# Attention on four partition groups per block of 64 queries, eight phases in each MLP unit

## The chip, the cores and the metric

The kernel runs on one core of a Trainium2 chip. The metric is the device time of one execution in microseconds (us), the median of three. The core has five engines that run their own instruction streams and meet at semaphores: TensorE (PE; weight loads are PEld), VectorE (DVE), ScalarE (ACT), GpSimd (POOL) and SyncE (SP), which issues the transfers. A product in fp32 shows as two records on PE, each with its weight load.

## The reference

Four batches of 576 tokens go through attention, a wide MLP and a mixture of experts with soft slots. Cut to what matters:

```python
# attention: batch 4, heads 8, seq 576, head_dim 64, blocks of 64 tokens
scores = q @ k.T / 8                       # per head, 576 x 576
mask = block_i >= block_j                  # a query sees its own block of 64 and all before
attn = softmax(where(mask, scores, -1e9))
x = (attn @ v) as (2304, 512)              # tokens x (heads * head_dim)

# MLP: 512 -> 2048 -> 512
h = x @ w_in
g = where(h >= 1, h, where(h <= -1, 0, (h + 1) ** 2 / 4))
y = g @ w_out

# 8 experts of 4 slots, 512 -> 1024 -> 512
logits = y @ phi
slot_in = softmax(logits, over tokens).T @ y
slot_out[e] = relu(slot_in[e] @ w1[e]) @ w2[e]
out = softmax(logits, over slots) @ slot_out
```

The work is fp32. The MLP's products are made of three in a faster format: each operand is split in a high and a low part (`x_hi`, `x_lo`, `w_hi`, `w_lo`, `g_hi`, `g_lo`).

## The kernel before

**Attention** goes by 16 pairs of heads (two heads' q and k lie on 64 partitions each) and in three *phases* for each pair, 48 in all. A phase takes some tiles of 128 queries: type r0 the tiles 0 and 2, r1 tile 1 and the last 64 queries of both heads, r2 tile 3 (`GROUPS`, line 156). Its steps, each written as a small function of one engine's program:

- PE `scores` (496): queries times keys, as 64x64 tiles, four side by side. In a tile of 128 queries the first 64 must not see the last 64 keys; a product of two constant tiles, the *veil* (505), puts a large negative number there.
- DVE `maxima` (937), ACT `exps` (804) with the row's sum as a by-product, DVE `inverses` of the sums (945, 947), POOL `normalise` (1165), which scales the probabilities.
- PE `transposes` (550): probabilities turned by products with the identity, up to four 128x128 tiles into a PSUM bank (a *fill*); ACT (816) and DVE (954) copy the fills to `prob_t`.
- PE `times_v` (569): v times the turned probabilities gives x transposed; ACT `copy_x` (828 to 834) takes the high part, DVE `split_x` (964 to 972) the rest.

**The MLP** runs in 6 units of 384 tokens and 16 steps, a step for 128 of the 2048 columns. `first(i)` (592 to 594) gives h in PSUM bank 7; ACT `gate` (845), DVE `gate` (980, 983), ACT `split_g` (852) and DVE `split_g` (989) make g; two steps later `second` (612 to 614) adds to y in banks 4 to 6. In unit 0 the weights are split as well: ACT `split_w` (839) and POOL `split_w_lo` (1170). The *side work* of a unit is done during the next one: y is turned back to token order (`turn_y`, 629), logits, their exponentials and the slots' sums. Behind the last unit are the experts, whose weights come by DMA (`load_expert`), and the outputs.

**Order.** Nothing is planned at run time. All engines walk over the same *ticks*; tables say what is done in a tick, and the functions of one tick stand in a fixed order in each program. An even tick from `M0` on holds a `first`, an odd one a `second`. Before that are the ticks of `PRO_PHASES` = 12 phases, one a tick. The next 12 phases are spaced 7/3 ticks, the others 8/3 (`SC`). A unit holds 32 ticks. PSUM banks are dealt out in the same walk: `hold` gives a user its banks, `before[key]` is what must be drained from them first; scores have banks 0 and 1 in the MLP, and fills, products with v and side work take turns in banks 2 and 3, one bank each.

## Time and profile before

| | |
|---|---|
| three runs | 708.45, 709.77, 710.73 us, median 709.77 |
| profiled execution | 709.41 us, its span 708.1 |
| busy share of the span | PE 92%, PEld 73%, DVE 49%, ACT 39%, POOL 19% |
| chain that ended last | PE 75%, DVE 6%, ACT 5%, DMA 3%, issue 3% |
| first product of MLP units 0 to 5 at | 61.71, 183.81, 262.76, 377.97, 486.54, 558.08 us |
| end of the MLP, of the span | 633.87, 708.09 us |

The span runs from the first to the last instruction; the time holds some 1.3 us more. "Busy" of PE has pipelined matmuls with modelled ends, so a busy PE is not one at its peak. The chain is followed back from the last instruction, at each step to what released it. The stages lie one behind another: attention alone, six units with or without attention beside them, the tail of experts.

### The profile page before, as it was taken

To read this page: it belongs to the slowest core of one execution; us is meant where nothing else is said; L and a number is where in the kernel's file an instruction comes from. 1 tells how busy PE (TensorE), PEld (TensorE's weight loads), DVE (VectorE), ACT (ScalarE), POOL (GpSimd) and SP (SyncE) were. 2 spreads that over 40 slices of the span, in tenths; PEclk is the share of its full clock that TensorE was granted. 3 is DMA by queue.
4 is the path that set the end of the run, shared out by engine and by line. 5 is a ranking of instruction groups with operands and counts; after the bars stand their busy time and mean duration, and the time that the engine had idled before them with its cause. 6 is when DMAs were issued, how large, how long until landed. Compare 5 with 4: busy or idle time off the path is not lost.

```text
span 708.1 us, 12319 instructions
## 1 busy us (share of the span) xinstructions
PE 652.5 (92%) x4714; PEld 518.8 (73%) x4714; DVE 344.9 (49%) x742; ACT 273.9 (39%) x689; POOL 136.3 (19%) x217
## 2 busy tenths in 40 slices
PE   5786889988999999999999999999999999996975
PEld 3565777877888888787888777888888988972322
DVE  4565665554444456455554556543443435334214
ACT  4566555533332245344443544432322232230103
POOL 2455555456000012211121121210000000000000
PEclk9999999998999999999999999999999999997997
DMA  7552214435813343113325202225723545689967
GB/s 276 180 181 61 93 42 159 140 106 183 281 34 118 120 151 138 35 68 103 111 71 218 77 1 78 77 103 178 297 80 139 198 179 185 256 311 395 382 254 267
DMA packets 30138, 112.01 MB, mean 158 GB/s; under 512 B 3968, under 2 KB 4992, under 8 KB 28800
## 3 DMA queue, kind: packets, MB, share of 16 engines
q1 hardware_dynamic: 30080, 111.23, 43.2%
q8 instruction: 38, 0.62, 0.4%
q14 instruction: 20, 0.16, 0.1%
HBM read 98.11 MB, written 13.11 MB: 157 GB/s over the span
## 4 chain that ended last, share of the span: by engine, by line
PE 75%; DVE 6%; ACT 5%; DMA 3%; issue 3%; SPq 2%; POOL 0%; DVEq 0%; ACTq 0%
PE banks L612 9%; PE banks L592 9%; PE banks L594 9%; PE banks L593 9%; PE banks L613 9%; PE banks L614 9%; PE banks L569 5%; PE banks L496 5%; PE banks L550 4%; ACT prob L804 2%; PE banks L683 2%; DMA w_sb<-w 2%; DVE stats L937 2%; DVE g_full L980 2%; PE banks L629 1%
## 5 line engine op out<-in xcount | busy, mean ns | idle before, releaser
L980 DVE SCALAR_TENSOR_TENSOR g_full<-g_a 128x384 f32<-128x384 f32 x96 | 67.7, 706 | 149.7 <-ACT g_a L845 149.6
L1165 POOL TENSOR_SCALAR prob<-prob,inv 128x384 f32<-128x384 f32 (+2 forms) x144 | 81.0, 580 | 301.4 <-DVE inv L947 301.4
L592 PE MATMUL banks<-x_hi,w_hi 128*128 128x384 f32 x384 | 135.8, 354 | 1.0 <-issue 1.0
L594 PE MATMUL banks<-x_hi,w_lo 128*128 128x384 f32 x384 | 130.0, 339 | 0.0
L593 PE MATMUL banks<-x_lo,w_hi 128*128 128x384 f32 x384 | 129.6, 337 | 0.0
L612 PE MATMUL banks<-w_hi,g_hi 128*128 128x512 f32 x288 | 118.1, 410 | 0.0
L845 ACT ACTIVATE g_a<-banks,small 128x384 f32<-128x384 f32 x96 | 55.9, 582 | 152.0 <-PE banks L594 151.8
L614 PE MATMUL banks<-w_hi,g_lo 128*128 128x512 f32 x288 | 113.9, 395 | 0.0
L613 PE MATMUL banks<-w_lo,g_hi 128*128 128x512 f32 x288 | 113.8, 395 | 0.0
L804 ACT ACTIVATE prob<-banks,stats 128x384 f32<-128x384 f32 (+2 forms) x144 | 77.7, 549 | 79.2 <-DVE stats L937 77.5
L937 DVE TENSOR_REDUCE stats<-banks 128x1 f32<-128x384 f32 (+2 forms) x144 | 66.0, 514 | 85.7 <-PE banks L505 64.7
L852 ACT ACTIVATE g_hi<-g_full 128x384 fp32r<-128x384 f32 x96 | 50.7, 528 | 94.2 <-DVE g_full L983 94.1
L592 PEld LDWEIGHTS banks<-x_hi,w_hi 128*128 128x128 f32 x384 | 72.7, 189 | 9.9 <-issue 6.7
L593 PEld LDWEIGHTS banks<-x_lo,w_hi 128*128 128x128 f32 x384 | 72.8, 189 | 2.5
L496 PE MATMUL banks<-qk_sb 64*64 64x320 f32 (+7 forms) x640 | 62.6, 428 | 11.7 <-POOL qk_sb L1157 6.2
L594 PEld LDWEIGHTS banks<-x_hi,w_lo 128*128 128x128 f32 x384 | 72.6, 189 | 0.0
L989 DVE SCALAR_TENSOR_TENSOR g_lo<-g_full,g_hi 128x384 fp32r<-128x384 f32 x96 | 56.6, 590 | 31.8 <-ACT g_hi L852 29.8
L550 PE MATMUL banks<-ident,prob 128*128 128x128 f32 (+1 forms) x400 | 57.1, 277 | 12.5 <-POOL prob L1165 5.0
L612 PEld LDWEIGHTS banks<-w_hi,g_hi 128*128 128x128 f32 x288 | 54.6, 190 | 17.3 <-issue 7.2
L614 PEld LDWEIGHTS banks<-w_hi,g_lo 128*128 128x128 f32 x288 | 54.3, 189 | 12.1
L550 PEld LDWEIGHTS banks<-ident,prob 128*128 128x128 f32 (+1 forms) x400 | 45.4, 140 | 21.8 <-issue 11.5
L569 PE MATMUL banks<-prob_t,v_sb 128*64 128x128 f32 (+2 forms) x896 | 55.6, 270 | 6.0 <-ACT prob_t L816 5.3
(108 smaller groups left out, 633.1 us busy)
## 6 DMA issues: line engine op xcount, KB each, us to landing
w_lo<-w_scr SPq DMA_DIRECT2D x40, 512.0 KB, 3.2
w_hi<-w_scr SPq DMA_DIRECT2D x40, 512.0 KB, 4.2
w_sb<-w SPq DMA_DIRECT2D x10, 2048.0 KB, 9.2
w_sb<-w SPq DMA_DIRECT2D x22, 512.0 KB, 11.8
qk_sb<-qk SPq DMA_DIRECT2D x16, 576.0 KB, 4.5
w_raw<-w_mlp SPq DMA_DIRECT2D x16, 512.0 KB, 5.6
out<-o_sb SPq DMA_DIRECT2D x18, 256.0 KB, 3.0
v_sb<-v_main SPq DMA_DIRECT2D x16, 256.0 KB, 3.4
```

The source lines that it names most:

```text
L496: mm = pe.matmul(flat[to, q0 + k0:q0 + k1], query, sb[rows, S + k0:S + k1], start=True, stop=True, skip_group_check=True)
L550: mm = pe.transpose(bank[0:keys, b, P * k:P * k + P], prob[a % 2][:, o:o + keys], ident[:])
L569: mm = pe.matmul(bank[64 * hd:64 * hd + 64, b, c:c + w], v_sb[p % 2][:, kb, hd, :], prob_t[a % 2][:, src:src + w], start=(kb == 0), stop=( ...
L592: pe.matmul(o, wh, xh, start=(c == 0), stop=False)
L593: pe.matmul(o, wh, xl, start=False, stop=False)
L594: mm = pe.matmul(o, wl, xh, start=False, stop=(c == DC - 1))
L612: pe.matmul(o, gh, wh, start=(f == 0), stop=False)
L613: pe.matmul(o, gh, wl, start=False, stop=False)
L614: mm = pe.matmul(o, gl, wh, start=False, stop=(f == FF - 1))
L804: act.activation(prob[a % 2][:, c:c + w], flat[:, q0:q0 + w], ACT.Exp, bias=stats[:, a % 2, n:n + 1], scale=1.0, accum_out=rsum[:, a % 2, ...
L980: dve.scalar_tensor_tensor(out=g, in0=w, scalar=0.5, in1=w, op0=ALU.min, op1=ALU.mult).then_inc(s_gv, 1)
L1165: pool.tensor_scalar(v, v, inv[:, b, n:n + 1], 1.0, ALU.mult, ALU.mult).then_inc(s_norm, 1)
```

## The change

Scores, exps and products with v now go by blocks of 64 queries: each phase is one of three types with two, five and two blocks, and each has 480 columns of probabilities for each head. One block of both heads fills the 128 partitions as four groups of 32: the query's half (first or second 32) by the key's parity (even or odd group of 32 keys). A query's row thus lies on two partitions, 32 apart. Its maximum and its sum are put together from both: four DVE instructions carry the maxima of one group to its partner (`other`), and a product on PE with a constant matrix `twin` adds the sums (`totals`). No block sees keys that it must not, so there are no veils. The probabilities are turned on DVE by transposes of 32x32 tiles from SBUF to SBUF (`turn`), for which the groups are laid out; the PE transposes and the copies of their fills are gone. Products with v run on quarters of the array, 64 partitions by 64 columns, for one half of the queries each. `copy_x` and `split_x` are one instruction each.

`PRO_PHASES` is 8, and `M0` = 11. Each of MLP units 0 to 4 has eight phases, whose scores lie at ticks -2, 1, 5, 9, 13, 16, 20 and 24 of the unit; unit 5 has none. The phases are put in another order, by *visits* of a pair: r0 and r1 of pairs 0 to 3 before the MLP, in unit 0 four r2 and then four r1, in unit 1 four times r0, r2, in unit 2 four times r0, r1, in unit 3 as in unit 0, in unit 4 as in unit 1. The two heads' exps are in two ticks in the MLP, the totals two ticks behind the scores, `turn` three, products with v four. v comes by one transfer a visit in a new layout; three quarters of w2 are loaded early, for two.

```diff
+        BLOCKS = [(5, 8), (0, 1, 2, 3, 4), (6, 7)]
+        keys_of = lambda b: 32 * (b + 1)
-        PRO_PHASES = 12
-        M0 = PRO_PHASES + 2
+        PRO_PHASES = 8
+        M0 = PRO_PHASES + 3
...
+            u, k = divmod(a - PRO_PHASES, 8)
+            SC.append(a if a < PRO_PHASES else M0 + 2 * FF * u - 2 + 15 * k // 4)
+        early = lambda a: a < PRO_PHASES
+        total_at = {SC[a] + (1 if early(a) else 2): a for a in range(PHASES)}
+        turn_at = {SC[a] + (2 if early(a) else 3): a for a in range(PHASES)}
+        PV = [SC[a] + (3 if early(a) else 4) for a in range(PHASES)]
+                exps_at.setdefault(SC[a] + (hd if SC[a] >= M0 else 0), []).append((a, hd))
...
             if t in pv_at:
-                hold_next(("pv", pv_at[t]), turning)
+                b0 = 4 if t < M0 and pv_at[t] % 2 else 2
+                hold(("pv", pv_at[t]), [b0, b0 + 1])
...
             def scores(a):
+                for n, b in enumerate(BLOCKS[r]):
+                    for group in range(4):
+                        half, odd = divmod(group, 2)
+                        for hd in range(2):
+                            rows, c0 = slice(64 * hd, 64 * hd + 64), COL[r][n]
+                            to = bank[32 * group:32 * group + 32, bank_of["scores", a, hd], c0:c0 + keys_of(b)]
+                            keys = sb[rows, 1, 0:64 * (b + 1)].rearrange("p (j a n) -> p j a n", a=2, n=32)
+                            query = sb[rows, 0, 64 * b + 32 * half:64 * b + 32 * half + 32]
+                            mm = pe.matmul(to.rearrange("p (j n) -> p j n", n=32), query, keys[:, :, odd, :],
+                                           start=True, stop=True, skip_group_check=True)
+            def totals(a):
+                pe.wait_ge(s_exp, ALL_EXPED(a))
...
+                pe.matmul(bank[:, bank_of["total", a], 0:2 * nb].rearrange("p (h n) -> p h n", h=2), twin[:],
+                          rsum[:, a % 2, :, 0:nb], start=True, stop=True).then_inc(s_total, 1)
             def times_v(a):
+                pe.wait_ge(s_pt, MOVED[a])
+                for j in range(top + 1):
+                    n0 = sum(b < j for b in BLOCKS[r])
+                    src = slice(32 * (ROW[r] * j + n0), 32 * (ROW[r] * j + nb))
+                    for half in range(2):
+                        rows = slice(64 * half, 64 * half + 64)
+                        for hd in range(2):
+                            mm = pe.matmul(bank[64 * hd:64 * hd + 64, b0 + half, 32 * n0:32 * nb],
+                                           v_sb[w % N_V][rows, j, hd, :], prob_t[a % 2][rows, hd, src],
+                                           start=(j == 0), stop=(j == top), skip_group_check=True)
...
             def maxima(a):
+                for n, b in enumerate(BLOCKS[r]):
+                    dve.tensor_reduce(own[:, s, :, n], bank[:, b0:b0 + 2, COL[r][n]:COL[r][n] + keys_of(b)], AX.X,
+                                      ALU.max, negate=True).then_inc(s_own, 1)
+                dve.wait_ge(s_own, OWN[a])
+                for g in range(4):
+                    src = own[32 * (g ^ 1):32 * (g ^ 1) + 32, s, :, 0:nb]
+                    dve.tensor_tensor(other[32 * g:32 * g + 32, s, :, 0:nb], src, src, ALU.min).then_inc(s_other, 1)
+                dve.wait_ge(s_other, OTHER(a))
...
+                dve.tensor_tensor(shift[:, s, :, 0:nb], own[:, s, :, 0:nb], other[:, s, :, 0:nb],
+                                  ALU.min).then_inc(s_shift, 1)
+            def turn(a):
+                dve.wait_ge(s_norm, ALL_NORMED(a))
...
+                for n, b in enumerate(BLOCKS[r]):
+                    src = prob[s][:, :, COL[r][n]:COL[r][n] + keys_of(b)].rearrange("p h (j n) -> p h j n", n=32)
+                    dst = prob_t[s][:].rearrange("p h (j n) -> p h j n", n=32)
+                    dve.transpose(dst[:, :, n:n + ROW[r] * b + 1:ROW[r], :], src).then_inc(s_pt, 1)
...
              for t in range(TICKS):
+                if t in turn_at:
+                    turn(turn_at[t])
                 if t in scores_at:
                     maxima(scores_at[t])
                 if 0 <= i < MLP_STEPS and not odd:
                     gate(i)
                 if 0 <= i < MLP_STEPS and odd:
                     split_g(i)
+                if t in total_at:
+                    inverses(total_at[t])
...
                 if t in pv_at:
                     split_x(pv_at[t])
...
             def normalise(a):
+                for hd in range(2):
+                    for n, b in enumerate(BLOCKS[r]):
+                        v_ = prob[s][:, hd, COL[r][n]:COL[r][n] + keys_of(b)]
+                        pool.tensor_scalar(v_, v_, inv[:, s, hd, n:n + 1], 1.0, ALU.mult, ALU.mult).then_inc(s_norm, 1)
...
-            for e, q in W2_EARLY:
-                load_expert(EXPERTS + e, q)
+                if t == PV[PHASES - 1] + 14:
+                    load_expert(EXPERTS + 2, 0)
+                    load_expert(EXPERTS + 3, 0)
+            load_expert(EXPERTS + 2, 1)
```

The order on DVE in the MLP, one phase and its neighbours; before (`prob_t` copies at 954, `stats` the maxima):

```order
L945 TENSOR_SCALAR inv<-rsum 128x3 [waits s_norm,s_exp]
L947 RECIPROCAL inv<-inv 128x3 [waits s_inv]
L954 COPY prob_t_112<-banks 128x512 [waits s_pv,s_turn]
L980 SCALAR_TENSOR_TENSOR g_full<-g_a 128x384 [waits s_y,s_ga]
L983 SCALAR_TENSOR_TENSOR g_full<-g_a,g_full 128x384 [waits s_gv]
L937 TENSOR_REDUCE stats<-banks 128x1 [waits s_exp,s_scores]
L937 TENSOR_REDUCE stats<-banks 128x1
L989 SCALAR_TENSOR_TENSOR g_lo<-g_full,g_hi 128x384 [waits s_ghi]
L954 COPY prob_t_113<-banks 128x512 [waits s_pv,s_turn]
```

After, in unit 1 (`own`, `other`, `shift` are the maxima's steps, `prob_t` the transposed probabilities, `g_full` and `g_lo` the MLP's gate and split):

```order
L905 TENSOR_SCALAR inv<-banks 128x2x2 [waits s_norm,s_total]
L909 RECIPROCAL inv<-inv 128x2x2 [waits s_inv]
L919 STREAM_TRANSPOSE prob_t_116<-prob_114 128x2x6x32 [waits s_pv,s_norm]
L919 STREAM_TRANSPOSE prob_t_116<-prob_114 128x2x9x32
L888 TENSOR_REDUCE own<-banks 128x2 [waits s_scores]
L888 TENSOR_REDUCE own<-banks 128x2
L893 TENSOR_TENSOR other<-own 32x2x2 [waits s_own]
L893 TENSOR_TENSOR other<-own 32x2x2 x3
L897 TENSOR_TENSOR shift<-own,other 128x2x2 [waits s_exp,s_other]
L941 SCALAR_TENSOR_TENSOR g_lo<-g_full,g_hi 128x384 [waits s_ghi]
L932 SCALAR_TENSOR_TENSOR g_full<-g_a 128x384 [waits s_y,s_ga]
L935 SCALAR_TENSOR_TENSOR g_full<-g_a,g_full 128x384 [waits s_gv]
```

The transposes stand ahead of the next maxima and wait for POOL (`s_norm`) and for the products with v two phases back (`s_pv`); before, the copy of a fill stood there and waited for PE (`s_turn`). The inverses stand just ahead of them here, with a gate or a `split_g` before.

The order on PE where side work follows products with v; before, in unit 2 (`qk_sb`: scores, `veil`, `prob_t`: products with v, `y_tok`: `turn_y`):

```order
L496 MATMUL banks<-qk_sb_107 64x448 [waits s_exp]
L496 MATMUL banks<-qk_sb_107 64x512
L496 MATMUL banks<-qk_sb_107 64x448
L496 MATMUL banks<-qk_sb_107 64x512
L505 MATMUL banks<-veil 64x64 x2
L569 MATMUL banks<-prob_t_113,v_sb_115 64x256 [waits s_pt_v,s_pt_a,s_v1]
L569 MATMUL banks<-prob_t_113,v_sb_115 64x256
L569 MATMUL banks<-prob_t_113,v_sb_115 64x128 x4
L629 MATMUL banks<-ident,y_tok 128x128 [waits s_pt_v,s_ytok_a]
L629 MATMUL banks<-ident,y_tok 128x128 x3
```

After, in unit 1, the same place:

```order
L594 MATMUL banks<-w_hi_75,g_hi 128x512 [waits s_ytok_a]
L595 MATMUL banks<-w_lo_74,g_hi 128x512
L596 MATMUL banks<-w_hi_75,g_lo 128x512
L521 MATMUL banks<-qk_sb_110 32x192 [waits s_exp,s_scaled]
L521 MATMUL banks<-qk_sb_110 32x192 x7
L521 MATMUL banks<-qk_sb_110 32x288 x8
L551 MATMUL banks<-prob_t_117,v_sb_112 64x64 [waits s_inv,s_xlo,s_pt]
L551 MATMUL banks<-prob_t_117,v_sb_112 64x64 x27
L551 MATMUL banks<-prob_t_117,v_sb_112 64x32 x4
L611 MATMUL banks<-ident,y_tok 128x128 [waits s_xlo,s_ytok_a]
L611 MATMUL banks<-ident,y_tok 128x128 x3
L574 MATMUL banks<-x_hi,w_hi_84 128x384 [waits s_ga,s_w3]
```

`turn_y` waited for the DVE copy of a fill (`s_pt_v`); it now waits for the split of x of the phase just multiplied with v (`s_xlo`), whose banks it takes over.

## Rows read from the trace of the kernel before

**Rows 1.** One window a row: its length, then busy us and instructions of each engine, clock, DMA share, GB/s
```profile
0.00:61.71 61.71, 43.69 (x557) 31.58 (x557) 36.46 (x103) 35.52 (x115) 30.37 (x53) 1.00 0.55 195
61.71:183.81 122.10, 109.97 (x858) 90.89 (x859) 69.47 (x130) 57.90 (x143) 60.67 (x86) 0.96 0.36 117
558.08:633.87 75.79, 75.79 (x388) 66.10 (x387) 31.73 (x60) 22.30 (x42) 0.00 (x0) 1.00 0.64 233
633.87:708.09 74.22, 53.63 (x351) 20.63 (x349) 23.09 (x43) 12.96 (x24) 0.00 (x0) 0.85 0.83 322
335.88:390.05 54.17, 54.17 (x444) 45.03 (x443) 29.14 (x69) 24.03 (x69) 11.65 (x20) 1.00 0.36 131
604.50:625.44 20.94, 20.94 (x107) 18.97 (x106) 8.38 (x15) 5.55 (x11) 0.00 (x0) 1.00 0.70 250
```

**Rows 2.** The same windows view for line 592 alone, the first product of `first`
```profile
335.88:390.05 54.17, 11.34 (x33) 6.00 (x32) 1.00 0.36 131
604.50:625.44 20.94, 6.74 (x21) 3.76 (x20) 1.00 0.70 250
```

**Rows 3.** PE timeline before the MLP: start, length, engine, line, operation, tiles, count
```profile
36.30 1.09 PE L496 MATMUL banks<-qk_sb 64*64 64x448 f32 x8
37.10 0.29 PE L505 MATMUL banks<-veil 64*64 64x64 f32 x4
37.32 1.28 PE L550 MATMUL banks<-ident,prob 128*128 128x128 f32 x8
38.52 1.09 PE L569 MATMUL banks<-prob_t,v_sb 128*64 128x128 f32 x16
```

**Rows 4.** DVE groups by line and form: busy us, mean ns, idle before
```profile
L983 DVE SCALAR_TENSOR_TENSOR g_full<-g_a,g_full 128x384 f32<-128x384 f32 x96 | 53.6, 558 | 3.3
L937 DVE TENSOR_REDUCE stats<-banks 128x1 f32<-128x512 f32 x32 | 20.6, 685 | 28.7 <-PE banks L505 28.7
L937 DVE TENSOR_REDUCE stats<-banks 128x1 f32<-128x128 f32 x32 | 9.0, 281 | 0.0
L1129 DVE CAST c<-l_tok 128x576 fp32r<-128x576 f32 x2 | 0.8, 452 | 0.0
```

**Rows 5.** DVE timeline, small instructions at the kernel's start
```profile
0.82 0.11 DVE L1050 MEMSET veil<- 128x64 f32 x1 [0.82 <-PEq L1236]
0.90 0.11 DVE L1051 MEMSET veil<- 128x64 f32 x1
```

**Rows 6.** DVE timeline, the two inverses of one phase
```profile
337.47 0.16 DVE L945 TENSOR_SCALAR inv<-rsum 128x4 f32<-128x4 f32 x1
337.67 0.18 DVE L947 RECIPROCAL inv<-inv 128x4 f32<-128x4 f32 x1
```

**Rows 7.** ACT timeline, exps one behind the other
```profile
9.03 0.58 ACT L804 ACTIVATE prob<-banks,stats 128x384 f32<-128x384 f32 x1 [7.01 <-DVE stats L937]
9.60 0.36 ACT L804 ACTIVATE prob<-banks,stats 128x128 f32<-128x128 f32 x1
9.94 0.58 ACT L804 ACTIVATE prob<-banks,stats 128x384 f32<-128x384 f32 x1
```

**Rows 8.** ACT groups by line and form
```profile
L845 ACT ACTIVATE g_a<-banks,small 128x384 f32<-128x384 f32 x96 | 55.9, 582 | 152.0 <-PE banks L594 151.8
L839 ACT ACTIVATE w_hi<-w_raw 128x1024 fp32r<-128x1024 f32 x16 | 17.0, 1060 | 3.6 <-DMA w_raw<-w_mlp 3.6
```

**Rows 9.** POOL groups by line and form, the normalising
```profile
L1165 POOL TENSOR_SCALAR prob<-prob,inv 128x512 f32<-128x512 f32 x32 | 24.2, 770 | 103.5 <-DVE inv L947 103.5
L1165 POOL TENSOR_SCALAR prob<-prob,inv 128x128 f32<-128x128 f32 x32 | 12.0, 375 | 0.0
```

**Rows 10.** PE timeline, side work behind products with v
```profile
292.87 0.63 PE L629 MATMUL banks<-ident,y_tok 128*128 128x128 f32 x4 [1.57 <-DVE prob_t L954]
```

**Rows 11.** Timeline of POOL and DVE in MLP unit 0
```profile
71.70 2.36 POOL L1170 TENSOR_TENSOR w_lo<-w_raw,w_hi 128x1024 fp32r<-128x1024 f32 x1
72.54 1.94 DVE L980 SCALAR_TENSOR_TENSOR g_full<-g_a 128x384 f32<-128x384 f32 x1 [1.97 <-ACT g_a L845]
```

More of the change, by code:

```diff
@@ L20, in counted, with counted_in, build @@
     return {key: n + 1 for n, key in enumerate(keys)}
-def build(nc, qk, v_main, v_tail, w_mlp, phi, w1, w2, out):
-    pairs, _, two_s = qk.shape
-    S = two_s // 2
-    D = v_main.shape[-1]
-    KB = -(-S // P)
+def counted_in(slots, step):
+    return [step * (slots[:n + 1].count(s)) for n, s in enumerate(slots)]
+def build(nc, qk, v, w_mlp, phi, w1, w2, out):
+    pairs, _, _, S = qk.shape
+    D = v.shape[-1]
     FF = w_mlp.shape[0]
@@ L540, in transposes @@
-            def transposes(a, i):
-                blocks, b = FILLS_OF[a % 3][i], bank_of["fill", a, i]
-                pe.wait_ge(s_norm, max(NORMED[a, hd, t] for hd, t, _ in blocks))
-                if a == 0 and i == 0:
-                    pe.wait_ge(s_diag, DIAG_IDENT)
-                for key in before["fill", a, i]:
-                    pe.wait_ge(*drained(key))
-                for k, (hd, t, kb) in enumerate(blocks):
-                    keys = P if kb < 4 else 64
-                    o = PROB_AT[a % 3][hd, t] + P * kb
-                    mm = pe.transpose(bank[0:keys, b, P * k:P * k + P], prob[a % 2][:, o:o + keys], ident[:])
-                mm.then_inc(s_turn, 1)
@@ L735, in pe_program @@
                         second(i - LAG)
-                if t < M0 and t in scores_at:
+                if t in scores_at:
                     scores(scores_at[t])
-                for a, i in fills_at.get(t, []):
-                    transposes(a, i)
-                if t >= M0 and t in scores_at:
-                    scores(scores_at[t])
+                if t in total_at:
+                    totals(total_at[t])
                 if t in pv_at:
@@ L886, in act_program @@
                         split_g(i)
[L887 to L893 removed]
+                for a, hd in exps_at.get(t, []):
+                    exps(a, hd)
                 if t in pv_at:
@@ L1069, in dve_program @@
                     split_g(i)
[L1070 to L1074 removed]
+                if t in total_at:
+                    inverses(total_at[t])
                 if t in pv_at:
```

437 lines of the change are left out of this document (169 added, 268 removed).

## The prediction

> **What bounds the kernel now.** I read the busy table by stages first, then the counts of single lines in two of its stretches, then the timelines. In the MLP the bound is PE: it is busy for 20.94 of 20.94 us at the end and for all of the 54.17 us from 335.88 on [rows 1]. The first stretch holds 5 MLP steps and no attention, for line 592 makes four products in each step and about 20 of its products lie there; the second holds 8 steps (32 products) [rows 2] and six attention phases. So one step costs PE 20.94/5 = 4.19 us (a `first` and a `second`, 2.1 each) and one attention phase (54.17 - 8 x 4.19)/6 = 3.44 us. The last unit takes 75.79 us [rows 1]; its 16 `first` and 18 `second` are 17 x 4.19 = 71.2, so the side work of one unit (turning y, logits, slots) is 4.6. Before the MLP there are 61.71 us of attention alone, behind it a tail of 74.22 us in which the DMA engines are 0.83 busy: transfers bound that part [rows 1].
>
> **PE gets less work.** Four products side by side of 448 and 512 columns take 0.80 us (36.30 to 37.10, mean 480 columns) [rows 3]. The changed scores pass 480 columns for each phase and head whatever its type, on eight tiles side by side: 0.80. Its products with v pass 480 columns on four tiles: 0.80. With the total (0.2) and some 0.2 of start and end for each of three groups I get 2.5 us a phase, for 3.44. What goes: the PE transposes (from 37.32 to 38.52, 1.2 us for one fill [rows 3]) and the veils. A phase now gets four ticks, that is two steps: PE needs 2 x 4.19 + 2.5 = 10.9 us for them. If PE alone counted, this were a gain of 48 x 0.94 = 45 us.
>
> **The other engines get a longer chain.** What was a copy out of PSUM beside other work is now a loop through VectorE's order: a phase's maxima cannot start before the transposes of the phase before, for both stand in DVE's queue, and the transposes wait there for POOL's normalising. I follow one phase of two blocks (r0, r2) inside the MLP from the end of its scores, with 0.05 for a hand-over:
> - Maxima: line 937 takes 0.281 for 128 elements and 0.685 for 512 [rows 4], 0.00105 an element; both heads in one instruction make 384 + 576 elements, 1.30. Four exchanges of 32 partitions: no row shows one. Independent small instructions start 0.08 apart [rows 5], dependent ones 0.20 [rows 6]; these four wait for nothing among themselves, so I take 4 x 0.08, then 0.20 for the shift. Together 1.85; the upper end is +0.48.
> - Exps of the first head: starts 0.57 apart for 384 columns and 0.34 for 128 [rows 7], so 0.39 + 0.48 = 0.87 for 192 and 288; then the copy of x, 0.3 (as for 128 columns). 3.1 so far. ACT's gate 0.58 [rows 8]; 3.7.
> - DVE's gate is two instructions of 0.558 [rows 4], 1.14; 4.9. ACT splits g, 0.58 for the same size; DVE splits it, 0.56; 6.1. These stand in front of the inverses.
> - Inverses 0.20 + 0.18 [rows 6]; 6.5. (The second head's exps and the total fit beside this.)
> - POOL: 0.375 for 128 and 0.770 for 512 [rows 9], so four instructions of 192 and 288 take 1.95; I take 1.9. DVE waits: nothing behind the transposes may pass. 8.5.
> - Transposes: no row shows one. Reading SBUF and writing it, 576 elements took 0.452 [rows 4], so 960 take 0.75 at the least; at DVE's PSUM rate of 0.00105 with two starts 1.21; twice that, 2.4, were the price if reading and writing each took a pass. I take 1.21, the rate that most rows on DVE have; 9.75.
> - The next gate stands before the next maxima, 1.14: **10.9 us**, just what PE needs.
>
> In a phase of five blocks (r1) the maxima take 2.05, the exps 5 x 0.31 = 1.6 for each head, and POOL ten instructions of 0.28 to 0.41, 3.4 by duration, 3.3 taken; the second head's exps now come last before the total. 2.05 + 1.65 + 0.35 + 0.6 + 1.65 = 6.3 to the total; split of g by ACT and DVE 1.2, inverses 0.4, POOL 3.35, transposes 1.45, gate 1.15: **13.9 us**. PE idles 3.0 us in each, and MLP units 0, 2 and 3 hold four each.
>
> VectorE has a rule of this in the Trainium skill ("VectorE: DVE Perf Modes", Two Vector instructions with no wait between them): an instruction whose operand starts in another group of 32 partitions than the one before is held until the earlier ones have finished. By it the four exchanges would not overlap; at the 0.20 of [rows 6] each phase were 0.48 longer and the time 733 + 48 x 0.48 = 756. No row of before has such a pair, so the rule stays out of the sum.
>
> **Side work meets the new banks.** Now a phase's products with v fill banks 2 and 3, the two that the side work takes its bank from. `turn_y` stands directly behind the products with v of the same tick and waits until x is copied and split out of them; ACT copies it only behind the exps of the phase just scored. In before this place already idles PE 1.57 us for another copy (292.87) [rows 10]. Now: 1.85 + 0.05 + 0.87 + 0.3 + 0.05 + 0.25 for the split is 3.4 behind the scores, less 1.0 of PE's products with v: 2.4 to 2.5, and the later `part` waits alike. 5 us in each of units 1 to 4, added to the loops since ACT's gate is late by as much.
>
> **Unit 0** has the split of w besides: 1.06 on ACT [rows 8], in the loop of four phases, 4; and POOL's 2.36 us w_lo, beside which a DVE gate of 0.56 took 1.94 [rows 11]: 1.4 for each collision, 16 of them, none to all on the loop (0 to 22), I take 8.
>
> **Before the MLP** DVE makes in one tick the maxima, the inverses of the phase before and, behind POOL, its transposes: 1.85 + 0.4 + 1.9 + 1.25 = 5.45 around r0 and 2.05 + 0.4 + 3.3 + 1.45 = 7.3 around r1 with the hand-overs, 12.8 a pair. The first exp comes at 9.03 [rows 7], then 0.5 later; its inverses end near 12.4. Three pairs to 50.8; then 3.6 to the inverses of phase 7, 3.3 POOL, 1.4 transposes, maxima, exps and both halves of x 4.5: `first` starts at 63.6 instead of 61.71, though four phases fewer lie before it.
>
> **Tail.** One more quarter of w2 (512 KB) is early and one comes sooner; at 322 GB/s [rows 1] that is 1.6 to 3.3, taken 2.4: 71.8. If transfers hide it anyway, 74.2.
>
> **The sum.** A unit is 8 x 4 ticks. Units 1 and 4: 8 x 10.9 = 87, 2 for the two phases that have but three ticks (PE 8.8, DVE about 9.9), side work 4.6, waits 5: 98.6. Units 2 and 3: 4 x 10.9 + 4 x 13.9 = 99, waits 5, 2 of the side work beside idle PE: 106. Unit 0: 99 + 4 + 8 = 111 (before 122.10). Unit 5 stays 75.8. 63.6 + 111 + 2 x 98.6 + 2 x 106 + 75.8 + 71.8 = 731.4, and 1.3 around the span as in the profiled run (709.41 for 708.1; its median of three 709.77): **733 us**.
>
> **Rivals.**
> - *PE stays the bound (faster).* If the loops lie below 10.9, the units are 87 + 4.6, unit 0 about 91, the start 60: 60 + 91 + 4 x 91.6 + 75.8 + 71.8 + 1.3 = 666, and 686 with the waits of the side work. For it: PE is 48 x 0.94 lighter, and each engine alone has room, DVE about 8 us of work in 10.9. Against: DVE waits inside its order. The point is an r1 loop of 11.9: 12 of them carry the 24 us to 709. POOL's ten instructions, if they overlap, or cheap transposes (0.75), go half the way. 0.33.
> - *Transposes at 2.4.* 1.2 more in each of 40 to 48 loops: 780 to 790. For it: nothing but the unknown; 0.07.
> - *Small products.* The scores and products with v are about 107 records in a phase for some 30. Eight records took 0.80 here [rows 3], bounded by their columns; at 0.035 each a phase were 3.7 on PE, 1.2 over, in the 36 phases at PE's pace: 775. 0.06. In the Trainium skill ("TensorE: Matmul & The Clock Gate", Back-to-back issue gap) starts are never nearer than about 25 ns; 107 of these and the total are 2.9, and the sum were 733 + 36 x 0.4 = 747.
> - *The exchange is even.* The longer loops in r1 take back just PE's saving: 707 to 712, 0.06.
>
> **How the numbers follow.** The forecast's own range is 714 to 756 (w_lo 0 to 22, exchanges to +0.48, tail), with 0.48. Slower by over 0.3%, about what a measurement of this kernel can tell from no change, is 0.48 + 0.07 + 0.06 = 0.61; within it 0.06; faster 0.33. Some 2 in 10 may lie outside, on both ends: 680 to 770.
>
> **What would show it.** DVE's idle time should stand before the transposes, with POOL's normalising as releaser, over 1.9 us in r0 and r2 and 3.3 in r1. PE's idle should stand at the totals of r1 phases (exps as releaser) and at `turn_y` and `part` (the split of x). Units 2 and 3 should be some 7 us longer than 1 and 4, and the start about as long as before. PE's phase should be 2.5; an r1 loop near 11 or PE busy throughout units 1 to 4 says that I was wrong, a transpose of over 1 us for one block that I was wrong the other way.

## The result, and the profile after

The changed kernel takes 793.73 us (median of four, 791.53 to 794.14), the kernel before on the same chip 710.25: 1.116 times the time (95% interval 1.112 to 1.121). It is slower, as forecast, but by 83 us where the sum said 23, and above the range. The windows view of the changed kernel, one row for each stage (its length, busy us and instructions of PE, PEld, DVE, ACT, POOL, then clock, the share of TensorE's full speed that was granted, DMA share, GB/s), answers to [rows 1]:

```profile
0.00:69.38 69.38, 34.86 (x944) 26.56 (x945) 35.40 (x136) 28.74 (x132) 28.39 (x69) 0.75 0.58 180
69.38:200.54 131.16, 101.03 (x1198) 84.87 (x1199) 73.71 (x165) 49.66 (x157) 64.14 (x114) 0.85 0.44 138
200.54:305.45 104.91, 95.38 (x1184) 79.04 (x1183) 58.71 (x154) 37.01 (x111) 16.94 (x36) 0.97 0.40 138
305.45:425.28 119.83, 102.57 (x1280) 85.08 (x1279) 61.37 (x179) 42.95 (x160) 21.91 (x60) 0.91 0.32 105
425.28:541.93 116.65, 97.83 (x1248) 81.53 (x1247) 61.49 (x179) 42.95 (x160) 23.60 (x64) 0.96 0.41 132
541.93:646.22 104.29, 94.11 (x1153) 78.58 (x1151) 58.71 (x150) 37.26 (x113) 15.65 (x34) 0.97 0.31 101
646.22:722.02 75.80, 75.80 (x388) 66.10 (x387) 31.74 (x60) 22.27 (x42) 0.00 (x0) 1.00 0.80 302
722.02:792.80 70.78, 52.11 (x352) 20.02 (x349) 22.99 (x43) 12.85 (x24) 0.00 (x0) 0.88 0.84 323
```

Unit 5 came as summed (75.8) and the tail a little shorter (70.8 for 71.8). PE, which was busy throughout two stretches of before [rows 1], now has gaps in every unit with attention: 30 us in unit 0, 10 in units 1 and 4, 17 to 19 in units 2 and 3. Against the sum: the start +5.8, unit 0 +20.2, units 1 and 4 together +12.0, units 2 and 3 +24.5, the tail -1.0.

The operations that no row of before had, as groups by line and form on DVE and POOL (busy, mean ns, idle before):

```profile
L893 DVE TENSOR_TENSOR other<-own 32x4 f32<-32x4 f32 x128 | 19.9, 156 | 4.1
L919 DVE STREAM_TRANSPOSE prob_t<-prob 128x512 f32<-128x512 f32 x16 | 10.7, 670 | 0.0
L1120 POOL TENSOR_SCALAR prob<-prob,inv 128x288 f32<-128x288 f32 x32 | 16.2, 507 | 0.0
L1120 POOL TENSOR_SCALAR prob<-prob,inv 128x32 f32<-128x32 f32 x32 | 9.4, 293 | 115.6 <-DVE inv L909 115.6
```

A transpose goes at the rate of a reduce (512 elements in 0.670 us; [rows 4] has 0.685), so the bound of 2.4 us is out. POOL's instructions lie near the line through [rows 9], by which these two would take 0.54 and 0.28.

The chain at a place where side work follows products with v, in unit 1 (timeline: start, length, engine, line; DVE and ACT, then the same stretch on PE):

```profile
219.12 1.23 DVE L888 TENSOR_REDUCE own<-banks 128x2 f32<-128x384 f32 x2 [0.43 <-PE banks L521]
220.38 0.71 DVE L893 TENSOR_TENSOR other<-own 32x4 f32<-32x4 f32 x4
221.13 0.16 DVE L897 TENSOR_TENSOR shift<-own,other 128x4 f32<-128x4 f32 x1
222.22 0.27 ACT L792 ACTIVATE x_hi<-banks 128x128 fp32r<-128x128 f32 x1
222.52 0.29 DVE L924 TENSOR_TENSOR x_lo<-banks,x_hi 128x128 fp32r<-128x128 f32 x1 [0.76 <-ACT x_hi L792]
```

```profile
218.94 1.14 PE L551 MATMUL banks<-prob_t,v_sb 64*64 64x64 f32 x64
222.96 1.08 PE L611 MATMUL banks<-ident,y_tok 128*128 128x128 f32 x4 [2.88 <-DVE x_lo L924]
223.69 0.67 PE L574 MATMUL banks<-x_hi,w_hi 128*128 128x384 f32 x1
225.12 0.52 PE L575 MATMUL banks<-x_lo,w_hi 128*128 128x384 f32 x1
```

The wait is the one that was forecast (x_lo, 2.88 us; [rows 10] had 1.57). Two things are not: the four exchanges take 0.75 to the shift, not 0.32, and behind the pause the same product of 384 columns takes 0.52 us, where it takes 0.33 to 0.35 otherwise. The `first` that begins at 223.69 lasts 3.99 us, not 2.2. The granted clock of three short windows, before, in and behind this `first` (columns as above), shows why:

```profile
215.00:219.00 4.00, 4.00 (x51) 2.85 (x50) 2.31 (x5) 0.85 (x2) 2.03 (x5) 1.00 0.34 136
223.70:227.40 3.70, 3.70 (x14) 3.70 (x13) 0.00 (x0) 0.60 (x1) 0.00 (x0) 0.50 0.04 9
229.00:233.00 4.00, 4.00 (x24) 3.65 (x23) 1.55 (x5) 1.89 (x5) 1.35 (x4) 1.00 0.00 0
```

It is 1.00 before the pause, 0.50 (1.2 of 2.4 GHz) in the 3.7 us behind it, and 1.00 again; PE had been idle for 2.88 us shortly before it fell.

Each phase has one `shift`. The time from the end of one to the end of the next, worked out from the trace, shows phase by phase where the sum holds. Phases are numbered from 0. A row gives the ticks to the next phase and, as "sum", what the prediction gave such a phase without side work; for six ticks it has no figure of its own, and 15 is PE's work in them (3 x 4.19 + 2.5).

```
phase, type   unit ticks  sum   after  side   fill   norm1  best3
16 r0         1    3       9.9   9.68   9.66   9.66   8.38   7.50
17 r2         1    4      10.9  10.92  10.94  10.85  11.11   9.71
18 r0 turn_y  1    4      10.9  17.79  12.88  14.91  16.56  12.05
19 r2 part    1    4      10.9  15.20  13.85  15.11  16.71  12.88
25 r1         2    4      13.9  13.92  13.19  14.87  12.36  10.93
26 r0 turn_y  2    4      10.9  17.21  13.55  15.59  17.21  12.21
27 r1 part    2    4      13.9  19.63  16.73  17.87  18.35  13.65
31 r1 last    2    6       15   21.05  21.00  19.65  17.34  17.34
39 r1 last    3    6       15   19.69  19.64  19.64  17.50  16.70
15 r1 last    0    6       15   24.02  23.98  25.65  19.53  18.38
```

The plain phases came out at 10.9 and 13.9, but not all of that is the loop. Of the plain phases of two blocks with four ticks, 22 and 30 (10.84 and 10.99 us) have PE busy all through, and phase 17 gets no shorter without POOL's normalising (norm1, 11.11): there the loop and PE's own 10.9 cannot be told apart. The loop shows in the phases with three ticks (9.68, and 8.38 in norm1) and in r1 (13.92, 12.36 in norm1, 10.95 in late_sc). That phase 25 hits 13.9 is in part luck. Its granted clock was 0.88; at 1.00 the same phase took 13.19 (side) and 13.22 (even). The misses are the phases with side work, the last phase of each unit, unit 0 as a whole, and the start.

### The profile page after: what moved, and what is told of

Its sections match the earlier page's. It is cut to its first block, busy times and chain, and to the rows that moved or that the text cites. A ratio compares the mean times of both kernels' runs of the same rounds, so it can differ in the third digit from the quotient of the medians.

```text
span 792.8 us, 19026 instructions
## 1 busy us (share of the span) xinstructions
PE 653.7 (82%) x7738; PEld 521.8 (66%) x7738; DVE 404.1 (51%) x1061; ACT 273.7 (35%) x897; POOL 170.6 (22%) x377
## 4 chain that ended last, share of the span: by engine, by line
PE 45%; DVE 22%; ACT 9%; issue 7%; POOL 7%; DMA 2%; SPq 1%; ACTq 0%; DVEq 0%
POOL prob L1120 7%; PE banks L574 6%; PE banks L594 6%; ACT prob L782 6%; PE banks L576 6%; PE banks L575 6%; DVE own L888 6%; PE banks L595 5%; PE banks L596 5%; DVE g_full L932 4%; DVE prob_t L919 4%; PE banks L551 3%; PE banks L521 3%; DVE other L893 2%; PE banks L665 2%
## 5 line engine op out<-in xcount | busy, mean ns | idle before, releaser
L1120 POOL TENSOR_SCALAR prob<-prob,inv 128x128 f32<-128x128 f32 (+8 forms) x288 | 109.0, 401 | 412.7 <-DVE inv L909 412.7
L782 ACT ACTIVATE prob<-banks,shift 128x128 f32<-128x128 f32 (+8 forms) x288 | 110.1, 403 | 164.1 <-DVE shift L897 164.1
L574 PE MATMUL banks<-x_hi,w_hi 128*128 128x384 f32 x384 | 143.8, 375 | 3.2 <-issue 3.2
L576 PE MATMUL banks<-x_hi,w_lo 128*128 128x384 f32 x384 | 137.0, 357 | 0.0
L575 PE MATMUL banks<-x_lo,w_hi 128*128 128x384 f32 x384 | 136.8, 356 | 0.0
L919 DVE STREAM_TRANSPOSE prob_t<-prob 128x384 f32<-128x384 f32 (+8 forms) x144 | 62.3, 484 | 90.8 <-POOL prob L1120 90.6
L551 PE MATMUL banks<-prob_t,v_sb 64*64 64x64 f32 (+4 forms) x2816 | 60.7, 238 | 33.4 <-issue 13.8
L551 PEld LDWEIGHTS banks<-prob_t,v_sb 64*64 64x64 f32 x2816 | 55.8, 145 | 49.1 <-issue 38.9
L888 DVE TENSOR_REDUCE own<-banks 128x2 f32<-128x384 f32 (+8 forms) x144 | 61.1, 478 | 32.2 <-PE banks L521 32.1
L521 PE MATMUL banks<-qk_sb 64*32 64x96 f32 (+8 forms) x2304 | 60.6, 339 | 5.4 <-POOL qk_sb L1112 5.4
```

The lines of the kernel that those rows point to most:

```text
L551: mm = pe.matmul(bank[64 * hd:64 * hd + 64, b0 + half, 32 * n0:32 * nb], v_sb[w % N_V][rows, j, hd, :], prob_t[a % 2][rows, hd, src], star ...
L574: pe.matmul(o, wh, xh, start=(c == 0), stop=False)
L575: pe.matmul(o, wh, xl, start=False, stop=False)
L576: mm = pe.matmul(o, wl, xh, start=False, stop=(c == DC - 1))
L782: act.activation(prob[a % 2][:, hd, c0:c1], bank[:, bank_of["scores", a, hd], c0:c1], ACT.Exp, bias=shift[:, a % 2, hd, n:n + 1], scale=1. ...
L888: dve.tensor_reduce(own[:, s, :, n], bank[:, b0:b0 + 2, COL[r][n]:COL[r][n] + keys_of(b)], AX.X, ALU.max, negate=True).then_inc(s_own, 1)
```

## The experiments

All change the changed kernel unless said otherwise; times are medians, ratios go by the kernel before on the same chip.

**fill.** Unread products where PE pauses.

```diff
+            def fill(b, n):
+                for k in range(n):
+                    pe.matmul(bank[:, b, 128:256], ident[:], ident[:], start=True, stop=True, skip_group_check=True)
...
+                if a >= PRO_PHASES and PHASE[a][2] == 1:
+                    fill(bank_of["total", a], 8)
                 pe.wait_ge(s_exp, ALL_EXPED(a))
...
+                    pe.wait_ge(s_ga, FF * (u + 1) + 3)
+                    fill(7, 10)
                 for key in before["turn_y", u, j]:
```

> Products that nobody reads (identity by identity, 128 columns) are put in front of waits at which PE stood: eight before the totals of each r1 phase in the MLP, ten before the first turn_y and ten before part in units 1 to 4. All other work and its order stay. Theory (the clock): a pause of PE costs its own length and then again, because the granted clock behind it is half; with the pauses filled the products behind them run at the full clock, and the kernel gets faster though it does more: 794 us falls by 15 to 30, to 764 to 779, and the granted clock of units 2 and 3 rises from 0.91 and 0.96 towards 1.00. Rival (pauses cost their own length alone, the long products behind them have another reason): no gain, 794 to 805.

Measured: 781.94 us, 1.098 (1.091 to 1.105). 12 us less with more work, a little short of the forecast. The place of the rows above, on PE:

```profile
219.79 2.50 PE L527 MATMUL banks<-ident 128*128 128x128 f32 x20
222.65 0.66 PE L620 MATMUL banks<-ident,y_tok 128*128 128x128 f32 x4 [0.36 <-DVE x_lo L936]
223.06 0.42 PE L580 MATMUL banks<-x_hi,w_hi 128*128 128x384 f32 x1
223.84 0.35 PE L581 MATMUL banks<-x_lo,w_hi 128*128 128x384 f32 x1
```

The wait for x_lo ends at the same time, and the products behind it take 0.35, at a granted clock of 1.00:

```profile
223.00:227.00 4.00, 4.00 (x25) 3.75 (x24) 0.90 (x2) 2.14 (x7) 0.00 (x0) 1.00 0.12 28
```

The clock of units 1, 2 and 4 is 1.00 (0.97, 0.91, 0.97 without), and they are 3.1, 5.0 and 3.0 us shorter. Unit 3 is 1.5 longer: its phases 34 and 35 lose 1.5 and 1.7, but the filled r1 phases behind them grow (phase 36: 16.0 for 12.6). So a pause costs its length and then, in these units, 3 to 5 us of half clock. Runs without any filler show the same price: phase 18, with the same instructions, took 14.98 us at a granted clock of 1.00 (even), 16.28 at 0.90 (wlo0) and 17.79 at 0.81 (the changed kernel). Which pause the fall follows differs from run to run: in even it is `part`, not `turn_y` (phase 19 16.72), in wlo0 both (phase 19 16.75).

**fill2.** fill, and the same in unit 0 (totals of all phases, products with v).

```diff
+                if PRO_PHASES <= a < 2 * PRO_PHASES:
+                    fill(b0, 8)
                 pe.wait_ge(s_pt, MOVED[a])
```

> As run fill, and in unit 0 eight of the unread products also stand in front of the totals of all phases and of every product with v, where PE paused for 1 to 5 us. Theory (the half clock behind the pauses of unit 0, 0.85 mean there, costs some 14 us): unit 0 falls from 131 by 6 to 12 us, its clock rises above 0.95, and the time from 782 to 770 to 776. Rival (unit 0 is bound by DVE, POOL and ACT, and PE's clock costs nothing there): no gain, 780 to 790.

Measured: 786.14 us, 1.106 (1.101 to 1.111); unit 0 133.8 us at a clock of 0.93, for 131.2 at 0.85. The rival holds: phases 10 to 15 take the same to within 0.5 us (phase 12 14.82 at a clock of 0.77, 14.86 at 1.00), so there the chain of the other engines is the bound, and PE's clock costs nothing. Phases 8 and 9 grow by 1.0 and 1.2; whether the filler itself holds them up is not shown.

**side.** Side work away from the products with v.

```diff
-        turn_y_at = {side_base(u) + 5 + j: (u, j) for u in range(UNITS - 1) for j in range(NJ)}
-        part_at = {side_base(u) + 9: u for u in range(UNITS - 1)}
+        turn_y_at = {side_base(u) + 6 + j: (u, j) for u in range(UNITS - 1) for j in range(NJ)}
+        part_at = {side_base(u) + 10: u for u in range(UNITS - 1)}
...
```

> Only the ticks of the side work are moved: turn_y from 5, 6, 7 to 6, 7, 8, part from 9 to 10, logits from 11 to 12, turn_d from 14 to 15, slots from 16 to 18, so that turn_y and part no longer stand directly behind products with v whose banks they take. Theory: the eight waits of 2.95 us go (24 us) and with them the half clock behind them (up to 14): 794 falls by 24 to 36, to 758 to 770, units 1 to 4 each 6 to 9 us shorter. Rival (VectorE's loop is the bound in these units and PE's wait there is slack): less than 8 us, 786 to 794.

Measured: 764.95 us, 1.075 (1.069 to 1.081): 29 us less. Phases 18 and 26 lose 4.9 and 3.7 us. The wait at that place (PE, unit 1) is what is left of 2.88:

```profile
222.75 0.63 PE L611 MATMUL banks<-ident,y_tok 128*128 128x128 f32 x4 [0.59 <-DVE x_lo L924]
```

**norm1.** POOL's normalising cut to one instruction a phase.

```diff
-                for hd in range(2):
-                    for n, b in enumerate(BLOCKS[r]):
-                        v_ = prob[s][:, hd, COL[r][n]:COL[r][n] + keys_of(b)]
-                        pool.tensor_scalar(v_, v_, inv[:, s, hd, n:n + 1], 1.0, ALU.mult, ALU.mult).then_inc(s_norm, 1)
+                v_ = prob[s][:, 0, 0:32]
+                pool.tensor_scalar(v_, v_, inv[:, s, 0, 0:1], 1.0, ALU.mult, ALU.mult).then_inc(s_norm, 1)
...
```

> POOL normalises only 32 columns of each phase with one instruction; the rest of the normalising is left out, so the probabilities stay unscaled. Everything else stays. Theory (POOL's normalising stands whole in the loop that runs through VectorE's order): 1.5 us less in each r0 and r2 phase and 2.9 in each r1 phase wherever the loop binds: some 17 us before the MLP, 12 x 2.9 = 35 in the r1 phases of units 0, 2 and 3, and 15 to 20 of clock: 794 falls to 715 to 735. Units 1 and 4, bound by PE and the waits of the side work, stay within 3 us. Rival (POOL runs beside other work and another wait, the exps or the exchange, ends last): less than 20 us gained.

Measured: 741.92 us, 1.043 (1.036 to 1.049). 52 us less, somewhat short: units 0, 2 and 3 lose 18.1, 11.0 and 9.5, units 1 and 4 2.1 and 3.7, as the loop says; but the start loses 6.5, not 17: its phases 3 and 5 take 7.35 and 7.06 us with and without the normalising. There another wait stood behind POOL's. DVE before the MLP in the changed kernel:

```profile
39.88 0.18 DVE L909 RECIPROCAL inv<-inv 128x4 f32<-128x4 f32 x1
43.34 0.29 DVE L924 TENSOR_TENSOR x_lo<-banks,x_hi 128x128 fp32r<-128x128 f32 x1 [3.28 <-ACT x_hi L792]
43.55 1.23 DVE L919 STREAM_TRANSPOSE prob_t<-prob 128x384 f32<-128x384 f32 x2
```

The split of x waits 3.28 us for ACT, whose copy stands behind the ten exps of an r1 phase; the transposes behind it wait for POOL no more.

**exch1.** One instruction in place of the four exchanges.

```diff
-                for g in range(4):
-                    src = own[32 * (g ^ 1):32 * (g ^ 1) + 32, s, :, 0:nb]
-                    dve.tensor_tensor(other[32 * g:32 * g + 32, s, :, 0:nb], src, src, ALU.min).then_inc(s_other, 1)
+                src = own[:, s, :, 0:nb]
+                dve.tensor_tensor(other[:, s, :, 0:nb], src, src, ALU.min).then_inc(s_other, 4)
```

> In place of the four exchanges of maxima between groups of 32 partitions there is one instruction on all 128 partitions that copies a partition's own maximum: the partner's maximum is left out. Theory (the four exchanges stand in the loop at 0.19 each, as the trace has them, not at the 0.08 of the sum): 0.57 less in each phase where the loop binds, 24 of 48 phases and some more in part, and the clock: 794 falls by 14 to 30, to 764 to 780. Rival (they are hidden beside a longer wait): under 4 us.

Measured: 770.20 us, 1.084 (1.078 to 1.090). 23.5 us less, in every stage with attention: they are in the loop. Some of it is half clock that did not come (phase 18 took 14.50 at a clock of 1.00). In the sum they had 0.32 of the 0.75 that they take. The run takes away 0.56, so in proportion the other 0.43 stands for some 18 of these 23.5 us; this is an estimate, spread over all the phases, the disturbed ones too.

**wlo0.** Zeros in place of POOL's difference in unit 0.

```diff
-                pool.tensor_tensor(lo_slot[s][:], raw_slot[s][:], hi_slot[s][:].bitcast(F32),
-                                   ALU.subtract).then_inc(s_wlo, 1)
+                pool.memset(lo_slot[s][:].bitcast(F32), 0.0).then_inc(s_wlo, 1)
```

> In unit 0 POOL writes zeros as the low part of the weights, in place of the difference that reads two operands of 1024 columns (2.36 us each, 16 of them); the low part of the weights is left out of the products by that, all else stays. Theory (collisions of POOL's long instruction with VectorE's gate, and normalising that stands behind it, lengthen unit 0's loop): unit 0 falls from 131 to 110 to 120 us and the time by 11 to 22. Rival (unit 0 is long because of its loops and the half clock alone): under 4 us.

Measured: 775.31 us, 1.091 (1.086 to 1.097); unit 0 116.3 us for 131.2. What the zeros take away is this, on POOL and DVE in the changed kernel (as [rows 11]):

```profile
82.94 2.35 POOL L1125 TENSOR_TENSOR w_lo<-w_raw,w_hi 128x1024 fp32r<-128x1024 f32 x1 [5.13 <-ACT w_hi L797]
83.36 2.34 DVE L932 SCALAR_TENSOR_TENSOR g_full<-g_a 128x384 f32<-128x384 f32 x1 [2.01 <-ACT g_a L803]
```

POOL still writes its zeros for 0.95 us a step, and the gate no longer suffers. Its group in unit 0, in the changed kernel and in wlo0:

```profile
L932 DVE SCALAR_TENSOR_TENSOR g_full<-g_a 128x384 f32<-128x384 f32 x15 | 23.1, 1540 | 17.2 <-ACT g_a L803 17.2
L932 DVE SCALAR_TENSOR_TENSOR g_full<-g_a 128x384 f32<-128x384 f32 x15 | 8.3, 553 | 19.3 <-ACT g_a L803 19.3
```

The run takes away the collision and 1.4 us of POOL's own time a step at once; how the 14.9 us divide between them is not shown.

**even.** The split of the weights one tick later, in even ticks.

```diff
-        split_w_at = {M0 + 2 * f - 5: f for f in range(FF)}
+        split_w_at = {M0 + 2 * f - 4: f for f in range(FF)}
```

> The changed kernel with this one edit alone: the split of the weights in unit 0 in even ticks. Theory (the collision counts about as much as POOL's whole difference, whose replacement by zeros took 14.9 us off unit 0): unit 0 falls from 131 by 6 to 15 us, the rest stays, time 779 to 788. Rival (the collision only moves to other instructions): within 4 us of 794.

Measured: 785.77 us, 1.109 (1.104 to 1.113); unit 0 123.1, but the start is 2.6 longer (71.9), so that both together gain 5.6. In unit 0 the gate's mean falls from 1.54 us to 0.77, but the split of g rises from 0.74 to 1.68: these are the groups of the run even in unit 0.

```profile
L941 DVE SCALAR_TENSOR_TENSOR g_lo<-g_full,g_hi 128x384 fp32r<-128x384 f32 x15 | 25.2, 1678 | 9.1 <-ACT g_hi L810 9.1
L932 DVE SCALAR_TENSOR_TENSOR g_full<-g_a 128x384 f32<-128x384 f32 x15 | 11.6, 773 | 6.5 <-ACT g_a L803 6.5
```

So the collision moved to another instruction; it did not go. That fewer wait for this one, which would explain the gain, is argued and not shown.

**late.** The loop opened: transposes a tick later and behind the maxima.

```diff
-        turn_at = {SC[a] + (2 if early(a) else 3): a for a in range(PHASES)}
-        PV = [SC[a] + (3 if early(a) else 4) for a in range(PHASES)]
+        turn_at = {SC[a] + (2 if early(a) else 4): a for a in range(PHASES)}
+        PV = [SC[a] + (3 if early(a) else 5 + ((a - PRO_PHASES) % 4 == 0)) for a in range(PHASES)]
...
-                if t in turn_at:
-                    turn(turn_at[t])
                 if t in scores_at:
                     maxima(scores_at[t])
...
                     inverses(total_at[t])
+                if t in turn_at:
+                    turn(turn_at[t])
...
```

> The transposes go behind the maxima, gates, splits and inverses of their tick on VectorE, in the MLP one tick later as well; products with v are one tick later in the MLP (two for two of eight phases), the side work two ticks later. No work is added or left out. Theory (the loop maxima, exps, total, inverses, normalising, transposes, next maxima is what binds): the transposes are no longer ahead of the next maxima, POOL's time is hidden behind a tick of other work, and PE bounds the units: 59 + 105 + 4 x 92 + 76 + 71 + 1 = 680, 680 to 705. Rival (VectorE has too much work, or the exps end last whatever the order): 760 or more.

Measured: 788.87 us, 1.109 (1.103 to 1.115). Only 5 us: a miss. Unit 0 lost 8.6, but units 1 and 4 grew by 8.7 and 5.6. The wait went from DVE to PE, which now stood before 30 of the 40 groups of products with v in the MLP, 67 us in all (PE and DVE, unit 1):

```profile
278.66 1.04 PE L521 MATMUL banks<-qk_sb 64*32 64x224 f32 x32
282.97 1.23 DVE L919 STREAM_TRANSPOSE prob_t<-prob 128x384 f32<-128x384 f32 x2
284.31 2.00 PE L551 MATMUL banks<-prob_t,v_sb 64*64 64x64 f32 x72 [2.32 <-issue]
```

The profile names no releaser here ("issue"), but PE goes on 0.11 us behind the end of the transposes. Maxima, gate and transposes end 4.5 us behind the scores; PE is there 2.2 us behind them.

**late_sc.** late, with scores ahead of the `first` or `second` of their tick.

```diff
+                if t >= M0 and t in scores_at:
+                    scores(scores_at[t])
                 if t >= M0:
                     i, odd = divmod(t - M0, 2)
...
-                if t in scores_at:
+                if t < M0 and t in scores_at:
                     scores(scores_at[t])
```

> The kernel of run late, and besides in the MLP PE issues a phase's scores ahead of the first or second of their tick, not behind it. In run late the loop through POOL was open, but PE stood some 2.4 us in front of the products with v of nearly every phase (maxima, gate, transposes end 4.5 us after the scores, PE gets there 2.2 us after them). Theory (what costs is PE's place in the chain: each wait that ends last on PE, with the half clock behind it): with 2.1 us more between scores and products with v these waits shrink to 0.3, PE is busy through units 1 to 4 at 92 to 95 us each, and the time is 690 to 710. Rival (VectorE and ACT are simply too full beside the MLP): 760 or more, with DVE idle below 10 percent of those units.

Measured: 729.58 us, 1.027 (1.020 to 1.033). 59 us less than late, with the same work: the place of the scores, not the amount of work beside the MLP, held PE. Not the 690 to 710 forecast: units 1 to 4 still take 97 to 104.

**late_pro.** late_sc, and before the MLP the products with v ahead of the totals, the copy of x ahead of the exps.

```diff
+                if t < M0 and t in pv_at:
+                    times_v(pv_at[t])
                 if t in total_at:
                     totals(total_at[t])
-                if t in pv_at:
+                if t >= M0 and t in pv_at:
                     times_v(pv_at[t])
...
+                if t < M0 and t in pv_at:
+                    copy_x(pv_at[t])
                 for a, hd in exps_at.get(t, []):
                     exps(a, hd)
-                if t in pv_at:
+                if t >= M0 and t in pv_at:
                     copy_x(pv_at[t])
```

The banks of totals and products with v before the MLP are dealt out anew for this order (not shown).

> The kernel of run late_sc, and besides before the MLP PE does the products with v ahead of the totals of a tick, and ACT copies x ahead of the exps. Theory: before the MLP no engine is the bound but the loop exps, copy of x, split of x, maxima, inverses, transposes; taking the copy and split of x out of it shortens a tick by 1.5 of 7 us, the start from 67 to 54 to 58, and the time by 9 to 13 against late_sc. Rival (the half clock of PE before the MLP sets its length): under 3 us.

Measured: 719.70 us, 1.014 (1.009 to 1.019). The 9.9 us are as forecast, but in part by luck: the start goes from 68.2 to 61.2 only, and 2.7 us came in unit 2, whose order the edit leaves alone. In run fill PE's clock in the start happened to be 0.93 (0.75 in the changed kernel; no filler stands there in either) and the start took 68.9 for 69.4, so PE's half clock is not its bound.

**best2.** late_pro, with the transposes straight behind the maxima in the MLP.

```diff
                     maxima(scores_at[t])
+                if t >= M0 and t in turn_at:
+                    turn(turn_at[t])
...
-                if t in turn_at:
+                if t < M0 and t in turn_at:
                     turn(turn_at[t])
```

> The kernel of run late_pro, and in the MLP the transposes stand straight behind the maxima on VectorE, ahead of the gate or split of that tick, so they end 1.1 us sooner. In late_pro PE still stood 0.8 to 1.4 us in front of products with v in units 1 to 4 (5 to 7 us a unit, 96.6 to 100.8 us each) and more in unit 0 (116.8). Theory (these waits end last on the transposes): units 1 to 4 fall to 92 to 96, unit 0 to 108 to 113, the time to 695 to 708, below the kernel before. Rival (the gate, now later, becomes what first and second wait for): 715 to 730.

Measured: 709.40 us over twelve runs, 0.9995 (0.997 to 1.003): level with the kernel before, and short of the 695 to 708 forecast. Units 1 to 4 take 93.6 to 98.1; unit 0 stays long, 118.3 for the 108 to 113 forecast.

**best3.** best2 with the edit of even.

> The kernel of run best2, and in unit 0 the split of the weights (ACT, then POOL) lies in even ticks, one tick later, behind ACT's gate, not ahead of it. In best2 POOL's 2.4 us difference starts together with VectorE's gate in nearly every step of unit 0 and the gate takes 2.4 us in place of 0.56. Theory (the collision of these two lengthens unit 0): VectorE is past its gate when POOL starts, unit 0 falls from 118 to 102 to 110 us and the time from 709 to 693 to 702, below the kernel before. Rival (POOL's instruction then meets the exchanges and splits, which suffer as much): unit 0 within 4 us of 118, time 705 to 713.

Measured: 698.27 us, 0.985 (0.982 to 0.988): 1.5% less than the kernel before, and 11 us less than best2. Four of its stages (the start, units 0, 2 and 4):

```profile
0.00:57.46 57.46, 35.06 (x944) 26.69 (x945) 36.75 (x136) 28.45 (x131) 28.44 (x69) 0.77 0.70 219
57.46:165.34 107.88, 90.73 (x1198) 76.80 (x1199) 81.47 (x167) 50.80 (x160) 64.48 (x104) 0.93 0.52 170
260.88:358.84 97.96, 93.17 (x1280) 77.98 (x1279) 62.43 (x178) 43.18 (x161) 23.67 (x60) 1.00 0.38 128
455.33:550.43 95.10, 92.81 (x1153) 77.20 (x1151) 57.89 (x147) 36.27 (x109) 16.90 (x34) 0.98 0.32 109
```

PE is busy for 95 to 98 percent of the two later units, for 93 us each, close to the 91.6 that the rival of PE as the only bound counted (87 + 4.6).

## Why the prediction was wrong

**The direction held, and the mechanism in part.** PE's phase fell from 3.44 to 2.2 to 2.4 us (sum 2.5). The loop through DVE's order and POOL was the bound in the r1 phases, as said (13.92 us; norm1, late_sc), and in the phases with three ticks; for the 10.9 of the others it is not shown. The releasers named in advance stand in the trace (what waited for what: us in all, times, longest):

```profile
DVE prob_t L919 <- POOL prob L1120: 90.6, 42, 3.4
PE banks L533 <- ACT prob L782: 33.2, 17, 6.4
PE banks L611 <- DVE x_lo L924: 11.9, 4, 3.3
PE banks L622 <- DVE x_lo L924: 12.1, 4, 3.6
```

These are POOL before the transposes, the exps before the totals, and x_lo before `turn_y` (611) and `part` (622). Unit 5 and the tail came within 1 us of the sum. Two signs missed: units 2 and 3 are 12 to 15 us longer than 1 and 4, not 7, and the start is 8 longer than before, not as long.

**The step that failed is the sum of disturbed phases**, 61 us in all; the four parts below make 64, and the tail and some plain phases came out shorter.

- *Side work*, +24, was summed as two waits of 2.5 us and 4.6 of products in units 1 and 4, 9.6, and 7 in units 2 and 3. The four phases that hold it took 13.6, 15.4, 14.4 and 14.1 us more than plain ones, 57.5 for 33.2. Three terms were wrong. The clock was left out altogether: behind the pauses the products ran at half clock, and in fill the phases around the pauses are 14 us shorter. In units 2 and 3 the sum let 2.6 of the 4.6 us of products pass beside idle PE, 5 in all; in fill these phases take 10.8 us more than plain ones in unit 2 and 10.6 in unit 1, so nothing passed. And the eight waits took 24.0 us, not 20, for the exchange (in exch1 they are 2.4 and 2.3 in unit 1, for 2.9 and 2.8).
- *The last phase of a unit* (+14 over units 1 to 4) has six ticks, and the sum let PE run on through them (15 us). They took 17.3, 21.1 and 19.7 in units 1 to 3 and, from the unit's end, 16.1 in unit 4. PE stands in order: at the totals, and four ticks behind the scores at the products with v, 0.89 and 2.09 us in unit 2, for exps and transposes:

```profile
408.40 0.39 PE L533 MATMUL banks<-rsum,twin 128*128 128x10 f32 x2 [0.89 <-ACT prob L782]
415.15 1.09 PE L551 MATMUL banks<-prob_t,v_sb 64*64 64x160 f32 x40 [2.09 <-DVE prob_t L919]
```

  Behind the second pause, from 416.70 to 420.40, the granted clock was 0.54. norm1 takes 2 to 5 us off the r1 ones, since POOL ends later than PE there.
- *Unit 0*, +20: collisions with POOL's difference were given 8 of 0 to 22; wlo0 puts that difference at 14.9, +7. The last phase (24.02 for 15, and 24.24 in wlo0) holds 9, and the exchange some 2 (exch1 takes 2.1 off the unit). By these about 2 stay unexplained, but norm1 takes 18.1 off this unit, so the parts may overlap, and the division is not shown.
- *The start*, +5.8: the loop was closed through POOL in every phase; in phases 3 and 5 it is closed through ACT, whose copy of x stands behind the exps (3.28 us of idle DVE). late_pro took it out there: 7.59 and 7.61 us in late_sc became 3.84 and 3.85.

The exchange is spread over all of these. The prediction gave the Trainium skill's rule on instructions whose operands start in another group of 32 partitions ("VectorE: DVE Perf Modes", Two Vector instructions with no wait between them) a sentence of its own and 23 us, outside the sum, and 0.08 from memsets inside it. The trace agrees with the rule: four exchanges start 0.19 apart (0.75 to the shift), each 0.03 behind the end of the one before, where two reduces of the maxima start 0.08 ahead of that end. exch1 prices them at 23.5 us in all. So 0.32 for the exchange was a term mis-sized by more than half.

**The rivals.** PE as the only bound (666 to 686) fell; the version nearest to it, best3, needed five edits of order (those of late, late_sc, late_pro, best2 and even) to get to 698. The transposes were cheap. The dense small products were no bound: 32 records of scores took 1.04 us and 64 of products with v 1.14, which is 18 ns each. So the 25 ns a record that the prediction quoted, and the 2.9 us a phase worked out from it, did not hold for these products on parts of the array.

Open: what of late_sc's remaining 97 to 104 us a unit was which wait; how unit 0's 20 us divide; whether the loop or PE sets the plain phases of 10.9.

## What to carry to other kernels

When work moves from a throughput engine to a chain over four engines, follow one item through every in-order queue, and then again through each irregular place (side work, a longer gap, the first unit): the plain phases were right to some 0.2 us here, in part by luck, and the miss lay in the irregular ones. Before counting an engine's idle time at its own length, look at what its clock did behind the last pauses of that kind. And where a loop binds, try its order first: the same instructions took 789 and 698 us.
